# Hashed attention with two MLPs on one core: random bits in two halves of the array, two pairs of PSUM banks for even and odd heads, values in three visits

## What was changed

`bits` makes eight matmuls of 192 columns instead of four of 384: the first half of the columns is taken from the upper 64 partitions, and the second from the lower 64, where the same head's data and projection also lie. Its result goes into the double bank `hot_bank` for even heads and into `odd_bank` for odd ones, in two halves, and `code` reads both halves. The values of a pair come in three visits of eight blocks, at steps 1, 3 and 5. ScalarE takes the seventh exponential ahead of all four copies of x, where two of the copies stood before it. The hot rows of the odd head move from step 10 to step 11, and its `hot_k_rows` from step 11 to step 0 of the next pair; the odd head's bits move from step 7 to step 6, both codes one step earlier; the fill tiles stand at steps 8 to 11, two each. The waits follow the new banks.

```diff
--- before.py
+++ after.py
@@ -43,7 +43,7 @@
 STEPS = 2 * QT
 BLOCKS, ROWS = SEQ // 32, 128 // 32
 HEADS = 2 * PAIRS
-CHUNKS = ((0, 3), (3, 7), (7, 11), (11, 15), (15, 19), (19, 24))
+CHUNKS = {1: (0, 8), 3: (8, 16), 5: (16, 24)}
 MARKS = 2
 KC = SEQ // HALF
 KX, KF, KF2 = DM // 128, FF // 128, FF2 // 128
@@ -223,10 +223,11 @@
         assert XLO + 207 * KB + EXTRA <= nc.sbuf_usable_end
 
         hot_bank = ctx.enter_context(nc.psum_tensor("hot_bank", [128, 2, 512], F32))
-        bank = [hot_bank[:, j, :] for j in range(2)]
-        bank += [ctx.enter_context(nc.psum_tensor(f"bank{j}", [128, 512], F32))[:, :] for j in (6, 7)]
+        odd_bank = ctx.enter_context(nc.psum_tensor("odd_bank", [128, 2, 512], F32))
+        bank = [two[:, j, :] for two in (hot_bank, odd_bank) for j in range(2)]
         pair_bank = [ctx.enter_context(nc.psum_tensor(f"pair_bank{j}", [128, 2, 512], F32)) for j in range(2)]
-        bits_bank, fill_bank = bank[2], bank[3]
+        bits_bank, fill_bank = (hot_bank, odd_bank), bank[3]
+        QUARTER = HALF // 2
 
         mlp = [(pair_bank[0][:, 0, :], pair_bank[0][:, 1, :]), (pair_bank[1][:, 0, :], pair_bank[1][:, 1, :]),
                (bank[0][:, :], bank[1][:, :]), (bank[2][:, :], bank[3][:, :])]
@@ -796,26 +797,25 @@
                 for k in range(STEPS):
                     if not first and k == 0:
                         keep_wp(p - 1)
-                    if not first and k == 6:
-                        keep_x(p - 1, 0)
-                        keep_x(p - 1, 1)
                     if k + 1 < STEPS:
                         exp(p, k + 1)
                     elif not last:
                         exp(p + 1, 0)
                     if not first and k == 6:
-                        keep_x(p - 1, 2)
-                        keep_x(p - 1, 3)
+                        for i in range(ROWS):
+                            keep_x(p - 1, i)
                     if first and k in (2, 3):
                         j = k - 2
                         act.wait_ge(w_loaded[j], 16)
                         copy(w_hi[j][:, :], w_raw[j][:, :]).then_inc(w_hi_done[j], 1)
                     if not last and k == 4:
                         q_high(2 * p + 2)
-                    if not last and k in (7, 10):
-                        hot_q_rows(2 * p + 2 + k // 10)
-                    if not last and k in (8, 11):
-                        hot_k_rows(2 * p + 2 + k // 11)
+                    if not first and k == 0:
+                        hot_k_rows(2 * p + 1)
+                    if not last and k in (7, 11):
+                        hot_q_rows(2 * p + 2 + k // 11)
+                    if not last and k == 8:
+                        hot_k_rows(2 * p + 2)
                     if first and k in (0, 1, 5, 6):
                         c = (0, 1, 5, 6).index(k)
                         act.wait_ge(wo1_loaded[c], 16)
@@ -1108,7 +1108,8 @@
                 dve.wait_ge(bits_done, n + 1)
                 if n > 1:
                     dve.wait_ge(hot_mm, 2 * (n - 1))
-                dve.tensor_scalar(codes[n % 2][:, :], bits_bank[:, 0:HALF], 0.0, shift[:, :],
+                dve.tensor_scalar(codes[n % 2][:, :].rearrange("p (b c) -> p b c", b=2),
+                                  bits_bank[n % 2][:, :, 0:QUARTER], 0.0, shift[:, :],
                                   ALU.is_gt, ALU.subtract).then_inc(codes_done, 1)
 
             def pair(p):
@@ -1128,9 +1129,9 @@
                         mark(dve, 1, first_marked)
                     if first and k == 5:
                         code(2)
-                    if k == 8 and not last:
+                    if k == 7 and not last:
                         code(2 * p + 3)
-                    if k == 10 and p + 2 < PAIRS:
+                    if k == 9 and p + 2 < PAIRS:
                         code(2 * p + 4)
                     if last and k == STEPS - 1:
                         sums_eps_of(p, 1)
@@ -1376,14 +1377,19 @@
 
                 landed(pe, n)
                 at_least(pe, codes_done, n)
-                if n > 4:
-                    pe.wait_ge(x_kept, 4 * ((n - 3) // 2 - 1) + 3)
-                for hf in range(2):
-                    cols = slice(HALF * hf, HALF * hf + HALF)
-                    for side in range(2):
-                        at0 = 64 * hf + 32 * side
-                        mm = pe.matmul(bits_bank[at0:at0 + 32, 0:HALF], pr[UP, 0, 0:32], raw(n)[UP, side, cols],
-                                       start=True, stop=True)
+                if n % 2 == 1:
+                    at_least(pe, x_kept, 4 * ((n - 3) // 2))
+                elif n > 0:
+                    pe.wait_ge(hot_q_done, max(n - 1, 2))
+                    pe.wait_ge(hot_k_done, max(n - 1, 2))
+                for part, rows in enumerate((UP, DOWN)):
+                    for hf in range(2):
+                        at = HALF * hf + QUARTER * part
+                        for side in range(2):
+                            at0 = 64 * hf + 32 * side
+                            mm = pe.matmul(bits_bank[n % 2][at0:at0 + 32, part, 0:QUARTER],
+                                           pr[rows, 0, CODES * part:CODES * part + 32],
+                                           raw(n)[rows, side, at:at + QUARTER], start=True, stop=True)
                 mm.then_inc(bits_done, 1)
 
             def hot_rows(n):
@@ -1393,8 +1399,11 @@
                 pe.wait_ge(codes_done, n + 1)
                 at_least(pe, hot_q_done, n)
                 at_least(pe, hot_k_done, n)
-                if n > 3 and n % 2 == 0:
-                    pe.wait_ge(x_kept, 4 * (n // 2 - 2) + 2)
+                if n % 2 == 0:
+                    if n > 3:
+                        pe.wait_ge(x_kept, 4 * (n // 2 - 2) + 2)
+                elif n > 1:
+                    pe.wait_ge(codes_done, min(n + 2, HEADS))
                 for hf in range(2):
                     pe.matmul(hot_bank[:, hf, 0:HALF], hot[:, hf, :, :], codes[n % 2][:, :],
                               start=True, stop=True).then_inc(hot_mm, 1)
@@ -1405,6 +1414,7 @@
                 if t == 0:
                     pe.wait_ge(w_ready[j], p + 1)
                 if kt == 0:
+                    pe.wait_ge(codes_done, min(2 * p + 4, HEADS))
                     at_least(pe, wp_kept, p)
                     at_least(pe, x_kept, 4 * p)
                 if p == 0 and kt % 2 == 0:
@@ -1420,9 +1430,7 @@
 
             def fill_tiles(p, k):
 
-                if p == 0:
-                    return {6: (0, 1), 7: (2, 3), 10: (4, 5), 11: (6, 7)}.get(k, ())
-                return {7: (0,), 8: (1, 2), 9: (3,), 10: (4, 5), 11: (6, 7)}.get(k, ())
+                return {8: (0, 1), 9: (2, 3), 10: (4, 5), 11: (6, 7)}.get(k, ())
 
             def pair(p):
                 for k in range(STEPS):
@@ -1433,13 +1441,13 @@
                     if p == 0 and k == 4:
                         bits(2)
                     if p + 1 < PAIRS:
-                        if k in (6, 10):
-                            hot_rows(2 * p + 2 + k // 10)
-                        if k == 7:
+                        if k in (6, 11):
+                            hot_rows(2 * p + 2 + k // 11)
+                        if k == 6:
                             bits(2 * p + 3)
                         if k == 9 and p + 2 < PAIRS:
                             bits(2 * p + 4)
-                    if p > 0 and k < len(CHUNKS):
+                    if p > 0 and k in CHUNKS:
                         values(p - 1, *CHUNKS[k])
                     for kt in fill_tiles(p, k):
                         fill(p, kt)
@@ -1447,7 +1455,7 @@
             def keep_warm(count):
 
                 for _ in range(count):
-                    pe.transpose(fill_bank[:, 0:128], ident[:, :], ident[:, :])
+                    pe.transpose(pair_bank[1][:, 1, 0:128], ident[:, :], ident[:, :])
 
             def three(dst, hi, lo, m_hi, m_lo, start, stop, partial=False):
 
```

## What the kernel has to compute

```python
# attention: B=2, H=8, S=768, D=64, proj is 64 x 6
q_bits = (einsum('bhsd,dk->bhsk', q, proj) > 0)
k_bits = (einsum('bhsd,dk->bhsk', k, proj) > 0)
q_bucket = sum(q_bits * 2 ** arange(6)); k_bucket = sum(k_bits * 2 ** arange(6))
mask = q_bucket[:, :, :, None] == k_bucket[:, :, None, :]
scores = where(mask, scale * q @ k.T, -1e9)
scores = scores - max(scores, -1)
attn = exp(scores); attn = attn / (sum(attn, -1) + 1e-9)
out = attn @ v
x = out.transpose(0, 2, 1, 3).reshape(1536, 512)
# first MLP, second MLP
x = ((x @ w1) * (x @ w2)) @ w3 @ w_out
return (sigmoid(x @ w_gate) * (x @ w_val)) @ wo2
```

## Where the time went without the edit

| what | before |
|---|---|
| median of 3 runs | 715.21 us (713.64 to 719.46) |
| profiled execution, own time | 715.74 us |
| its span | 713.9 us |
| PE busy, share of the span | 690.8 us, 97% |
| DVE / ACT / POOL busy | 404.1 / 365.8 / 349.3 us |
| one pair of heads, 103.8 to 132.6 us | 28.8 us: PE 27.63, DVE 23.91, ACT 18.76, POOL 18.60 busy |
| granted TensorE clock in that pair | 1.00 |
| DMA share in that pair | 0.66 |

### One profiled run, no edit

The page is one execution under the profiler, slowest core; times in us unless marked ns, Lnnn a source line. Parts: engine busy times, 40 slices in busy tenths (PEclk is TensorE's granted clock), DMA queues, the critical chain, the costliest instruction groups (busy, mean ns, idle before and its releaser), DMA issues.

```text
span 713.9 us, 15849 instructions
## 1 busy us (share of the span) xinstructions
PE 690.8 (97%) x6337; PEld 616.8 (86%) x6337; DVE 404.1 (57%) x642; ACT 365.8 (51%) x641; POOL 349.3 (49%) x279
## 2 busy tenths in 40 slices
PE   7789999999999999999999999999999999999998
PEld 5567776767777899999999999999999999888886
DVE  7988897888988973244263356333144253935100
ACT  4956676666677753533553346453534546505100
POOL 5695864856869876544582002355543551600000
PEclk8999999999999999999999999999999999999999
DMA  8938576675662511100110000101111012201001
GB/s 228 230 100 192 140 175 149 159 172 137 147 154 70 132 36 31 60 29 29 30 29 1 1 1 29 31 30 30 54 35 29 29 30 76 100 1 75 29 33 42
DMA packets 30285, 55.11 MB, mean 77 GB/s; under 512 B 4624, under 2 KB 18064, under 8 KB 30224
## 3 DMA queue, kind: packets, MB, share of 16 engines
q1 hardware_dynamic: 29920, 54.20, 29.2%
q10 hardware_dynamic: 304, 0.07, 0.0%
HBM read 48.30 MB, written 3.19 MB: 72 GB/s over the span
## 4 chain that ended last, share of the span: by engine, by line
PE 90%; DVE 6%; issue 2%; DMA 1%; ACT 1%; SPq 0%; DVEq 0%; ACTq 0%
PE pair_bank L1454 15%; PE pair_bank L1455 15%; PE pair_bank L1456 15%; PE pair_bank L1349 9%; PE hot_bank L1369 8%; PE hot_bank L1454 5%; PE hot_bank L1455 5%; PE hot_bank L1456 4%; DVE turned_p L1067 2%; PE bank L1413 2%; PE bank L1414 2%; PE bank L1415 2%; PE bank L1369 2%; DVE least L1041 2%; PE bank L1455 2%
## 5 line engine op out<-in xcount | busy, mean ns | idle before, releaser
L1208 DVE TENSOR_TENSOR u<-hot_bank,u 128x384 f32<-128x384 f32 x80 | 44.3, 555 | 137.7 <-ACT u L717 128.6
L717 ACT ACTIVATE u<-pair_bank 128x384 f32<-128x384 f32 x120 | 58.7, 491 | 112.4 <-PE pair_bank L1456 112.4
L759 ACT ACTIVATE prob<-pair_bank,least,matched 128x768 f32<-128x768 f32 x96 | 95.2, 992 | 41.1 <-DVE least L1041 38.4
L1349 PE MATMUL pair_bank<-mk,sq 128*128 128x386 f32 x384 | 91.6, 362 | 11.5 <-ACT prob L759 11.5
L1041 DVE TENSOR_REDUCE least<-pair_bank 128x1 f32<-128x770 f32 x96 | 90.9, 947 | 20.2 <-PE pair_bank L1349 19.4
L1067 DVE STREAM_TRANSPOSE turned_p<-prob 128x768 f32<-128x768 f32 x96 | 92.7, 966 | 10.3 <-PE bank L1369 10.0
L1349 PEld LDWEIGHTS pair_bank<-mk,sq 128*128 128x128 f32 x384 | 67.3, 194 | 32.8 <-ACT prob L759 20.5
L1454 PE MATMUL pair_bank<-y_hi,g_hi 128*128 128x384 f32 x240 | 80.8, 337 | 0.0
L569 POOL TENSOR_TENSOR g_sum<-g_raw,g_raw 128x256 f32<-128x256 f32 x20 | 18.1, 907 | 111.6 <-PE hot_bank L1456 111.5
L582 POOL TENSOR_TENSOR g_raw_lo<-g_raw,g_hi 128x768 fp32r<-128x768 f32 x20 | 37.5, 1874 | 64.7 <-ACT g_hi L717 64.7
L1369 PE MATMUL hot_bank<-turned_p,v_rep 32*64 32x192 f32 x1152 | 56.3, 328 | 1.6 <-issue 0.8
(11 more groups left out here) (190 smaller groups left out, 1826.4 us busy)
## 6 DMA issues: line engine op xcount, KB each, us to landing
qk_raw<-in_qk SPq DMA_DIRECT2D x32, 384.0 KB, 7.4
v_rep<-in_v SPq DMA_DIRECT2D x48, 192.0 KB, 4.7
w_raw<-in_w SPq DMA_DIRECT2D x16, 256.0 KB, 4.9
inverse_all<-inverse_rows SPq DMA_DIRECT2D x16, 192.0 KB, 3.4
wo_raw<-in_wo SPq DMA_DIRECT2D x12, 256.0 KB, 3.6
out<-out_sb SPq DMA_DIRECT2D x12, 256.0 KB, 2.0
sq<-sq SPq DMA_DIRECT2D x14, 192.0 KB, 3.5
wo_raw<-in_wo SPq DMA_DIRECT2D x4, 512.0 KB, 13.4
```

Of the source, the lines that this page charges most:

```text
L717: return act.activation(dst, src, ACT.Copy)
L759: act.activation(chunks(prob[k % 2][:, :]), scored[:, :, 0:HALF], ACT.Exp, bias=least[:, k:k + 1], scale=matched[:, k:k + 1], accum_out=ro ...
L1208: dve.tensor_tensor(acc, src, acc, ALU.add).then_inc(done, 1)
L1349: mm = pe.matmul(pair_bank[k % 2][:, kc, 0:HALF + MARKS], sq[hd][:, part, q0:q0 + 128], mk[hd][:, part, kc, :], start=(part == 0), stop=(p ...
```

## Measured

The kernel now needs 1.3% more time.

| what | before | after |
|---|---|---|
| median | 715.22 us (713.64 to 719.46, 4 runs) | 725.25 us (722.56 to 728.0, 4 runs) |
| after / before | | 1.0128, 95% interval 1.0094 to 1.0161 |
| profiled execution, own time / span | 715.74 / 713.9 us | 726.11 / 724.3 us |
| PE busy | 690.8 us | 685.2 us |

The change made the kernel slower by 1.3%, where 1.3% faster was forecast. TensorE has less to do, and the time grew all the same.

A forecast was written before the change was run, and what follows sets the result against it. The prediction took TensorE to bound the eight pairs of heads, so its savings counted at full size until VectorE or ScalarE took over: 715.2 - 14.5 + 5.5, near 706 us, range 699 to 714 us.

The forecast's parts named there:

- 21 visits fewer: Values blocks in seven pairs of heads: three fewer visits per pair, each saving 0.39 us of TensorE switching, 8.2 us together.
- shorter bits: Bits calls inside the pairs: fourteen calls fall from 0.78 to an estimated 0.47 us each, saving 4.3 us.
- an exponential taken ahead of two copies: Scores waiting for the exponential behind two copies of x: some 0.3 us saved in seven pairs, 2 us.
- tighter waits: Odd head's key rows before the first visit, no fill at steps 6 and 7, tighter fill: 0.9 us in six pairs, 5.5 us lost.
- strongest way to the slow side: ScalarE and VectorE late, visits starving VectorE of scores: a pair loses 3 us, giving 722 us; slower by over 1%: 0.10.
- the sum itself: Across the pairs of heads: TensorE savings from visits, bits and exponential count at full size, together 14.5 us.

## Looking back

### Why the prediction was wrong

The forecast was 706 us (699 to 714) against 715; the kernel took 725.25. It added up savings on TensorE: 8.2 us for 21 visits fewer, 4.3 us for shorter bits, 2 us for an exponential taken ahead of two copies; it put 5.5 us against them for tighter waits. Its strongest way to the slow side had ScalarE and VectorE late and gave 722 us. That way named waits that are in the trace, but not the largest part of the loss.

**Main cause: stalls of TensorE under the load of q and k, read as instructions that come late.** In the kernel after TensorE stands still in or beside the dense visits (a visit is a run of blocks of the values), for up to 3.6 us, where no semaphore is awaited, and starts again 2.5 to 2.8 us after the start of a 16 KB packet on the instruction queue. At two of them (87 and 149 us) that packet ran only when the load of q and k for a later head was over, and in the 3 us ahead of six such packets, four here and two in the kernel before, the DMA share was 0.87 to 1.00. With that load cut from 768 columns to 48 the kernel took 717.57 us, 7.7 us less than the 725.25 of the change, and the stalls within the visits of the pairs were gone. The same cut in the kernel before left it where it was (715.10 and 715.56 us). With the loads of v cut instead, about as many bytes but at another time of the pair, the stalls stayed and the kernel took 724.2 us. So some 7.7 of the 10 us go with that load: the runs show that the load costs this time and that the stalls leave with it. That the stalled engine lacks instructions is read from the packets' times, not tested by itself, and what in the hardware holds the packet up stays open. The kernel before has the weakness too, two stalls of 0.9 and 0.8 us in its visits, but its median shows nothing when they go.

Why the change made the stalls more frequent is partly shown. One visit of eight blocks is 64 matmuls, each with two records of the product and two of the weight load, 256 records in 2.6 us; before, four blocks came each 2.4 us. With the loads of q and k cut, the packets ran about every 4 us through the visits, and two visits start 4.4 us apart. By the Trainium skill, "Vector Engine (DVE) Microarchitecture Reference", section "Instruction fetch and dispatch", an instruction is 64 bytes; if that holds for TensorE's too, 16 KB are 256 instructions, an estimate of one packet per visit, which agrees with that spacing. Three visits alone, put into the kernel before, cost 3.3 us (718.82 against 715.56), with stalls of 0.5 to 1.3 us in four pairs. Why the whole change was hit harder than that was not settled.

**The visits: price right, worth wrong.** The forecast took it that what a visit costs TensorE beyond its matmuls counts at full size. The saved visits were priced at 0.39 us each, and the price holds: a visit of eight blocks took 2.78 us, eight times 0.324 and 0.19 for the switch, and the granted clock was 1.00 there. The Trainium skill, "TensorEngine Tiling (Array Packing)", section "Key Properties", says that a change of the tiling mode drains TensorE; the trace agrees as far as it shows these 0.19 us ahead of a visit and 0.20 behind it. But the 1.2 us per pair came back at once. At the start of a pair the second exponential is late in both kernels, 3.1 to 3.3 us behind the first: it stands behind ScalarE's copy of the fill (the weight product that TensorE makes between the scores). Three blocks of values used to run in that hole. The timeline after:

```profile
109.66 0.60 ACT L718 ACTIVATE wp<-odd_bank 128x512 f32<-128x512 f32 x1 [0.57 <-PE odd_bank L1425]
110.15 0.98 ACT L760 ACTIVATE prob<-pair_bank,least,matched 128x768 f32<-128x768 f32 x1
111.25 0.81 ACT L783 ACTIVATE mk<-hot_bank 64x768 fp32r<-64x768 f32 x1
111.28 0.96 PE L1350 MATMUL pair_bank<-mk,sq 128*128 128x386 f32 x4 [0.95 <-ACT prob L760]
```

TensorE waits 0.95 us there, and the first visit, which needs the odd head's key copy (the row of 111.25), then starts 1.24 us behind the start of the scores where a visit started 0.91 behind them before (109.82 to 110.73 us), 0.33 more. 0.95 + 0.33 is all that was saved. From the first exponential of a pair to VectorE's turn behind the last value the kernel before took 17.32 us (72.53 to 89.85) and the kernel after 17.47 (107.04 to 124.51). With the three visits alone in the kernel before, an undisturbed pair (a pair of heads without a stall as above) took the same 27.8 us, with a wait of 1.10 us in that place.

**The bits: size right, path wrong.** A call of the bits was put at 0.47 us and took 0.48. But it stands behind the values, and there the kernel is not bound by TensorE. The forecast took the busy time of the whole pair (TensorE 27.63 of 28.8 us, VectorE 23.91) as the bound of every part. Cut at the exponential behind the last value (that of step 7), an undisturbed pair of the kernel before reads (us, busy of PE, PEld, DVE, ACT, POOL, granted clock, DMA share, GB/s):

```profile
72.50:90.20 17.70, 17.56 (x425) 13.85 (x423) 14.08 (x25) 10.43 (x20) 13.30 (x11) 1.00 0.48 128
90.20:100.30 10.10, 9.72 (x55) 6.81 (x54) 10.08 (x19) 8.45 (x17) 5.56 (x6) 1.00 0.99 224
```

In the second stretch VectorE is busy for 10.08 of 10.10 us. What the change takes from TensorE there shortens nothing. Instead the change moved a code (VectorE's work on the signs of the bits) one step earlier, closer behind its bits, and VectorE, the bound, now waits for them:

```profile
131.80 0.62 DVE L1111 TENSOR_SCALAR codes<-hot_bank,shift 128x384 fp32r<-128x384 f32 x1 [0.33 <-PE hot_bank L1390]
```

From the turn behind the last value to the next pair it is 10.51 us before and 10.71 after.

**The exponential: a wait that was not on the path.** TensorE's 0.29 us of wait for it was read as a cost. The next exponential follows VectorE's turn, which waits for the end of the values in either order. With only the bits, the banks, this exponential and the packed fill left of the change, the kernel took 716.44 us against 715.56 (ratio 0.9999, interval 0.9975 to 1.0024), and from the exponential of step 6 to that of step 8 it had 5.5 us, as before. In the last pair the kernels with this order do worse: TensorE waits there in one piece, 2.87 us in the kernel after and 3.06 us in the one just named, where the kernel before has 0.96 and 1.10 us, and behind it the granted clock was 0.50 for 3.4 us in the kernel after. From the last pair's first exponential to the end they have 502.4 and 502.1 us, the kernel before 500.1. With the three visits alone the two waits stayed (0.96 and 1.06 us), so the joining comes with the other parts; which of them was not tested.

So the step that failed first is the sum itself: 14.5 us of TensorE's time were booked as time of the kernel. With the loads of q and k cut in both kernels the change costs 2.5 us (717.57 against 715.10; the intervals of the two against the kernel before overlap, so this part is small and uncertain; their undisturbed pairs are 28.2 and 27.8 us). The waits that the forecast named were put at 0.9 us a pair; in an undisturbed pair they took 0.95 and 0.33 us at its start and 0.46 ahead of the exponential of step 8, 1.7 us together. The 5.5 us set against the savings did not cover a stretch in which they have no worth at all. What was not in the forecast at all are the stalls put down to late instructions, 7.7 us. One of them stood in the very pair of the kernel before from which the forecast was made, in its chain of waits (start us, length us):

```profile
116.31 0.88 issue
```

The forecast's slow case came near the measured time, 722 us, by the sum of other waits, and that nearness is luck.

### What to carry to other kernels

Cut a period of the schedule at its joints and ask for each stretch which engine is full; an average over the period (TensorE busy for 27.6 of 28.8 us here) hides that VectorE was full in the second half and TensorE in the first. Before filler work is packed into fewer, denser pieces, look at what it covers where it stands: 1.2 us a pair of switching saved came back as 0.95 and 0.33 us of wait. Where TensorE shows a wait with "issue" in the middle of matmuls that await no semaphore, look for a packet of the instruction queue 2 to 3 us before its end and for a large load that it ran behind; in this kernel the cure would be to keep large loads from under the densest stretch of small matmuls.

### What the hardware showed that was not expected

While the kernel runs, instructions come by DMA, 43 packets of 16 KB on one queue in the trace after, through the DMA engines that also carry the data. All 25 stalls of 0.4 us or more without a named cause in the eight traces ended 2.3 to 2.9 us after such a packet started, two of the longest with the packet at the end of a load of twice 384 KB; the same program with 48 columns of q and k in place of 768 had none in the visits of the pairs. After one stall of 3.56 us the granted clock was at its lower level (1.2 GHz) for about 3.4 us, and the visit in it took 3.00 us from its first matmul to its last where an undisturbed one took 2.53; it was at that level for 3.4 us again after a wait of 2.87 us. The bits in the upper and lower 64 rows of the array, each half with its own bank, ran together: 192 columns in 0.48 us for all eight matmuls, against 0.78 us for 384 columns in four.
